# When the last v is loaded, and which engine writes the last pair's block sums, in an attention and expert kernel

## The chip, the cores and the metric

The kernel runs on one core of a Trainium2 chip. A core has TensorE (PE, matrix products), VectorE (DVE), ScalarE (ACT), GpSimd (POOL) and SyncE (SP), which here only issues transfers. The engines run their own instruction streams and meet at semaphores. The metric is the device time of one execution in microseconds (us).

## The reference

Attention with a narrow window and block sums, followed by a top-1 mixture of experts. Eight heads of 64 columns, two batches, 768 tokens; 8 experts.

```python
k_sum = k.reshape(B, H, nb, block, D).max(axis=3)      # block = 32, nb = 24
v_sum = v.reshape(B, H, nb, block, D).mean(axis=3)
scores_l = scale * np.matmul(q, k.transpose(0, 1, 3, 2))
mask_l = np.abs(pos[:, None] - pos[None, :]) < window  # window = 16
scores_s = scale * np.einsum('bhsd,bhnd->bhsn', q, k_sum) + np.log(block)
a = softmax(concat([where(mask_l, scores_l, -1e9), scores_s]))
out = np.matmul(a, np.concatenate([v, v_sum], axis=2))
...
expert_idx = np.argmax(x @ w_gate, axis=1)             # x: 1536 tokens x 512
disp[e, counts[e]] = x[i]                              # up to 384 tokens of each expert, in order
h = np.maximum(np.einsum('ecd,edf->ecf', disp, w1), 0.0)
y = np.einsum('ecf,efd->ecd', h, w2)
out[i] = gate_w[i] * y[expert_idx[i], pos[i]]
```

## The kernel before

Attention goes over eight pairs of heads (pair 0 to 7, `PAIRS`), each in two steps of three tiles of 128 queries (step G of 0 to 15, `STEPS`; step 2p and 2p+1 belong to pair p; `LAST` is 15). For 64 queries a tile `kwin` holds 24 block keys (`SUMS`) and 94 window keys, and `vwin` the values for them: its first 24 rows are block sums, the same 24 for each of the 12 groups of 64 queries (`TILES`), the others come by DMA (`load_windows`, eight transfers a pair). `vwin`, `vn`, `vfold`, `vsum`, `qn` and `kn` have two buffers each, for even and odd pairs.

The way of the block sums: SyncE loads v of a pair (`load_v`, L341) into `vn`; GpSimd adds eight rows to one in three steps (`fold_values`, L530 to L536, three counts of `v_folded`); TensorE multiplies by a matrix of 1/32 (`sum_v`, L1167) into `turn_ps[1]`; ScalarE copies the 24x128 result to `vsum` (`copy_vsum`, L766); GpSimd copies that twelvefold into `vwin` (`spread_vsum`, L543, 24x1536 elements). The values product (`values`, L1214) of the pair's first step waits for it and for the windows.

The order on every engine is the order of the code. SyncE, for p from 2 to 7: k of pair p, v of pair p-1, q of pair p, windows of pair p-1; at p = 7 also the store of the first batch's x (`x_rows`, L428). Behind the loop come v of pair 7, its windows, and, when `first_expert` is known, the first expert's w1 (L148). GpSimd, near the end of attention: block sums of pair 6 into `vwin`, block keys of pair 7 (L384), fold of pair 7, `choose_first` (six small operations, L630 to L636, on `key` and `mark`), the register load of the expert (L157), the gather of its early tokens (`gather`, L161 and three indirect transfers L166 into `xg`), the block sums of pair 7 into `vwin`, then counts. VectorE, step by step: row maxima of the next step (`nmax`, L927), copies of the turned probabilities (`prob_t`, L935), and the division (`guard`, `invert`, `norm`, L953, into `x_tok`); at step 12 six masks of slots `hot` (L1001) stand between copies and division, at step 13 the slots of the early tokens (`early_token`, L995). TensorE's step G: masks and scores of step G+1, turned x of step G-2 (`turn_x`, L1221), block sums of the next pair in odd steps, at step 13 the table of tokens (L1268, behind the division of step 12), turned probabilities (L1198), values (L1214). ScalarE: copy of turned x (`copy_x`, L782), `copy_vsum` in odd steps, exponentials of the next step (`exps`, L775); after those of step 15 the splits of w1 (L799), and then `x_hi` (L812) of the gathered tokens, which TensorE turned (L1286). VectorE's low halves, the logits of the second batch and the choice of its experts follow, and then 18 blocks of up and down products (L1394, L1428) for three experts, TensorE's work without gaps.

Of the kernel before, what the change touches and what calls it, by code (L numbers as in the profile page):

```python
# [13 lines left out]
ACT = mybir.ActivationFunctionType  # L14
# [15 lines left out]
def build(nc, q, k, v, w_gate, w1, w2, out):  # L30
    B, H, S, D = q.shape
# [3 lines left out]
    SUMS = S // BLOCK  # L35
    KEYS = SUMS + LOCAL
    CORE = SUMS + EDGE
    TILES = S // QT
    HP = H // 2
    PAIRS = B * HP  # L40
    STEPS = PAIRS * 2
# [25 lines left out]
    with ExitStack() as top:  # L67
# [103 lines left out]
        with ExitStack() as ctx:  # L171
# [22 lines left out]
            vwin = [sb(f"vwin{i}", [KEYS, TILES, 2, VD]) for i in range(2)]  # L194
# [20 lines left out]
        with ExitStack() as ctx:  # L215
# [116 lines left out]
            def load_q(engine, p):  # L332
                engine.dma_start(qn[p % 2][:], q_h[2 * p:2 * p + 2].rearrange("h (r t) d -> r h (t d)", t=Q_TOK)
                                 ).then_inc(q_loaded[p % 2], 16)
# [5 lines left out]
            def load_v(engine, p):  # L340
                engine.dma_start(vn[p % 2][:].rearrange("r h t d -> r h (t d)"),  # L341
                                 v_h[2 * p:2 * p + 2].rearrange("h (r t) d -> r h (t d)", t=K_TOK)
                                 ).then_inc(vn_loaded[p % 2], 16)
# [61 lines left out]
            @block.sync  # L405
            def _(sp):
                rows = x_rows.rearrange("(n p) d -> p n d", p=P)
                load_q(sp, 0)
                sp.wait_ge(q_loaded[0], 16)
                load_k(sp, 1)  # L410
                load_q(sp, 1)
                load_v(sp, 0)
                sp.wait_ge(zeros_set, ZEROS_FIRST)
                load_windows(sp, 0)
                for p in range(2, PAIRS):
                    sp.wait_ge(k_turned, 2 * p - 2)
                    load_k(sp, p)
                    if p >= 3:
                        sp.wait_ge(v_folded, 3 * p - 8)
                    load_v(sp, p - 1)  # L420
                    sp.wait_ge(q_turned, 2 * p - 2)
                    load_q(sp, p)
                    if p >= 3:
                        sp.wait_ge(pv_done, 2 * p - 4)
                    load_windows(sp, p - 1)
                    if p == PAIRS - 1:
                        sp.wait_ge(normed, STEPS_PER_BATCH)
                        sp.dma_start(rows[:, 0:TB, :], x_tok[0][:]).then_inc(early_x_stored, 16)  # L428
                    if p == 2:
                        sp.dma_start(wg[:, :, 0:E], w_gate.rearrange("(c p) e -> p c e", p=P)).then_inc(wg_loaded, 16)  # L430
                sp.wait_ge(v_folded, 3 * PAIRS - 8)
                load_v(sp, PAIRS - 1)
                sp.wait_ge(pv_done, STEPS - 4)
                load_windows(sp, PAIRS - 1)

                sp.wait_ge(first_ready, 1)
                e = first_of(sp)
                for c in range(DC):
                    load_w1(sp, e, c)
                sp.wait_ge(normed, STEPS - 2)  # L440
                sp.dma_start(rows[:, TB:NT, 0:DM - P], x_tok[1][:, :, 0:DM - P]).then_inc(x_stored, 16)
                for G in (STEPS - 2, LAST):
                    tiles = slice(x_tiles(G)[0], x_tiles(G)[0] + STEP_TILES)
                    mine = slice(tiles.start - TB, tiles.stop - TB)
                    sp.wait_ge(normed, G + 1)
                    sp.dma_start(rows[:, tiles, DM - P:DM], x_tok[1][:, mine, DM - P:DM]).then_inc(x_stored, 16)
                for c in range(W2_PARTS):
                    load_w2(sp, e, c)
                sp.dma_start(out.rearrange("(p z) d -> p z d", p=P), zeros[:].unsqueeze(1).to_broadcast([P, N // P, DM])
                             ).then_inc(out_zeroed, 16)  # L450
                sp.wait_ge(x_stored, 16 * X_STORES)

                sp.wait_ge(list_ready, 1)
                last_place = last_expert(sp)
                with sp.If(last_place > 0):
                    with sp.Fori(1, last_place + 1) as i:
                        e = expert(sp, i)
                        sp.wait_ge(w1_split, i * DC)  # L460
                        for c in range(DC):
                            load_w1(sp, e, c)
                        for c in range(W2_PARTS):
                            sp.wait_ge(w2_split, i * W2_PARTS - W2_PARTS + c + 1)
                            load_w2(sp, e, c)

            @block.gpsimd
            def _(pool):
# [200 lines left out]
                first_served = first_of(pool)  # L669
                pool.wait_ge(early_slots_ready, 1)  # L670
                gather(pool, 0, early_token, first_served, TB * P)
                spread_vsum(PAIRS - 1)

                count_served()
                token_payloads(1)
# [69 lines left out]
            def _(act):  # L745
# [16 lines left out]
                def copy_vsum(p):  # L762
                    act.wait_ge(vsum_done, p + 1)
                    if p >= 2:
                        act.wait_ge(vsum_spread, p - 1)
                    act.activation(vsum[p % 2][:].rearrange("n h d -> n (h d)"), turn_ps[1][0:SUMS, 0:2 * D], ACT.Copy  # L766
                                   ).then_inc(vsum_copied, 1)

                def exps(G, h):
                    act.wait_ge(max_done, 2 * G + h + 1)  # L770
                    if G >= 2:
                        act.wait_ge(probs_turned, 2 * G - 3 + h)
                    bank = score_ps[(2 * G + h) % 3]
                    for i in range(STEP_TILES):
                        last = act.activation(prob[G % 2][h][:, i, :], bank[:, i * KEYS:(i + 1) * KEYS], ACT.Exp,  # L775
                                              bias=nmax[G % 2][:, h, i:i + 1])
                    last.then_inc(exps_done, 1)
# [50 lines left out]
                for G in range(STEPS):  # L828
                    pair, half = divmod(G, 2)
                    if G >= 2:  # L830
                        copy_x(G - 2)
                    if half == 1 and pair + 1 < PAIRS:
                        copy_vsum(pair + 1)
                    if G == LAST:
                        split_w1(0, False, range(DC // 2, DC))
                    if G == 10:
                        copy_lg(0)
                    if G + 1 < STEPS:
                        exps(G + 1, 0)
                        exps(G + 1, 1)  # L840
                    if half == 0 and pair + 2 < PAIRS:
                        copy_odd_k(pair + 2, 0)
                        copy_odd_k(pair + 2, 1)
                    if half == 1 and pair + 2 < PAIRS:
                        copy_q(pair + 2, 0)
                        copy_q(pair + 2, 1)
                    if G == 11:
                        exps_of_logits(0)
                    if G == 14:
                        split_w1(0, False, range(0, DC // 2))  # L850
# [299 lines left out]
            def _(pe):  # L1150
# [159 lines left out]
                for G in range(STEPS):  # L1310
# [64 lines left out]
                    if G == 13:  # L1375
                        pe.wait_ge(early_slots_ready, 1)
                    if G == LAST:
                        pe.wait_ge(vsum_copied, PAIRS)
                        pe.wait_ge(x_copied, LAST - 3)
                        logits_turned(1, range(DC - 2), True)  # L1380
                    values(G)
# [126 lines left out]
```

## Time and profile before

| | |
|---|---|
| median of 3 runs | 211.52 us (210.96 to 212.25) |
| the profiled execution, its own time | 211.55 us |
| its span, first to last instruction | 209.8 us |
| busy, share of the span | TensorE 89%, VectorE 57%, ScalarE 50%, GpSimd 38% |
| chain that ended last, by engine | TensorE 59%, DMA 12%, GpSimd 8%, issue 6%, SyncE's queue 5%, VectorE 5%, ScalarE 2% |
| chain that ended last, by line | y_ps L1428 23%, h_ps L1394 18%, load of v 7%, load of q 5%, out_ps L1214 4% |
| mean granted clock of TensorE | 0.972 of full |

The page gives busy time by engine, then the span in 40 slices with TensorE's granted clock, then the chain of waits from the last instruction back. The chain tells what ended last; a wait on it is worth its length only until the next thing is late. The span is 1.75 us less than the execution's own time.

### The profile page before, as it was taken

The numbers are of one execution on the slowest core, as the hardware profiler recorded it, in microseconds if no ns is written. First come the engines' busy times: TensorE is split into PE (matmuls) and PEld (weight loads), VectorE is DVE, ScalarE is ACT, GpSimd is POOL, SyncE is SP. The second block draws the span as 40 slices with busy tenths as digits, with TensorE's granted clock in tenths as the row PEclk, the third lists the DMA queues.
The fourth block names the chain that finished last, engine by engine and source line by source line (L and its number), as shares of the span: only waits on it lengthen the run. The fifth ranks groups of instructions, "written<-read, shape, count | busy, mean of one in ns | idle before, by whom it ended". The sixth has DMA issues, their size and how long they took to land.

```text
span 209.8 us, 5007 instructions
## 1 busy us (share of the span) xinstructions
PE 187.1 (89%) x1784; PEld 159.5 (76%) x1784; DVE 119.9 (57%) x257; ACT 104.5 (50%) x238; POOL 80.4 (38%) x163
## 2 busy tenths in 40 slices
PE   0587999999999979898899799999999999999960
PEld 0465778787777757687799688899988899998850
DVE  3537997898977995799945690044594005640000
ACT  2356878798776932970534571135492134431110
POOL 6447953857555475500075002145001127100112
PEclk9999999999999995899999999999999999999995
DMA  5799989899897936999999907618420114200111
GB/s 150 192 205 241 233 138 242 161 218 223 172 263 213 279 65 219 333 369 349 405 368 402 357 10 230 273 53 291 157 100 23 40 41 113 82 3 0 50 50 50
DMA packets 35061, 38.62 MB, mean 184 GB/s; under 512 B 20128, under 2 KB 23712, under 8 KB 35040
## 3 DMA queue, kind: packets, MB, share of 16 engines
q1 hardware_dynamic: 33152, 32.44, 55.3%
q0 software_dynamic: 1680, 5.51, 7.4%
q10 hardware_dynamic: 208, 0.39, 0.6%
q8 instruction: 13, 0.21, 0.4%
q14 instruction: 8, 0.07, 0.2%
HBM read 29.68 MB, written 8.65 MB: 183 GB/s over the span
## 4 chain that ended last, share of the span: by engine, by line
PE 59%; DMA 12%; POOL 8%; issue 6%; SPq 5%; DVE 5%; ACT 2%; POOLq 1%; DVEq 0%
PE y_ps L1428 23%; PE h_ps L1394 18%; DMA vn<-in_v 7%; DMA qn<-in_q 5%; PE out_ps L1214 4%; PE prob_ps L1198 2%; PE score_ps L1184 2%; POOL xg L166 2%; PE turn_ps L1154 2%; SPq L352 2%; SPq L351 2%; PE score_ps L1173 2%; PE x_ps L1286 1%; DMA out<-y,scatter_idx 1%; POOL vfold L530 1%
## 5 line engine op out<-in xcount | busy, mean ns | idle before, releaser
L1029 DVE SCALAR_TENSOR_TENSOR h_lo<-h_ps,h_hi 128x384 fp32r<-128x384 f32 x24 | 13.2, 554 | 39.5 <-ACT h_hi L862 39.5
L712 POOL DMA_INDIRECT out<-y,scatter_idx x9 | 9.1, 1007 | 66.4 <-ACT y L871 66.4
L1394 PE MATMUL h_ps<-x_hi,w_hi 128*128 128x384 f32 x96 | 30.7, 340 | 0.8 <-DVE h_lo L1029 0.8
L1394 PE MATMUL h_ps<-x_lo,w_hi 128*128 128x384 f32 x96 | 30.2, 335 | 0.0
L1394 PE MATMUL h_ps<-x_hi,w_lo 128*128 128x384 f32 x96 | 30.1, 336 | 0.0
L1428 PE MATMUL y_ps<-w_hi,h_hi 128*128 128x512 f32 x72 | 28.2, 391 | 0.0
L1428 PE MATMUL y_ps<-w_hi,h_lo 128*128 128x512 f32 x72 | 28.1, 390 | 0.0
L1428 PE MATMUL y_ps<-w_lo,h_hi 128*128 128x512 f32 x72 | 28.1, 390 | 0.0
L775 ACT ACTIVATE prob<-score_ps,nmax 128x118 f32<-128x118 f32 x96 | 25.5, 362 | 3.3 <-DVE nmax L927 3.3
L862 ACT ACTIVATE h_hi<-h_ps 128x384 fp32r<-128x384 f32 x24 | 11.8, 492 | 30.7 <-PE h_ps L1394 30.7
L871 ACT ACTIVATE y<-y_ps,gate_now 128x512 f32<-128x512 f32 x9 | 6.2, 690 | 35.5 <-PE y_ps L1428 35.5
L927 DVE TENSOR_REDUCE nmax<-score_ps 128x3 f32<-128x354 f32 x32 | 15.3, 521 | 6.5 <-PE score_ps L1184 6.0
L753 ACT ACTIVATE qt<-turn_ps 64x384 f32<-64x384 f32 x30 | 15.4, 514 | 7.1 <-PE turn_ps L1154 6.6
L935 DVE COPY prob_t<-prob_ps 118x384 f32<-118x384 f32 x32 | 16.4, 551 | 4.3 <-PE prob_ps L1198 4.2
L1394 PEld LDWEIGHTS h_ps<-x_hi,w_hi 128*128 128x128 f32 x96 | 17.8, 188 | 1.4 <-DVE h_lo L1029 1.1
L1394 PEld LDWEIGHTS h_ps<-x_lo,w_hi 128*128 128x128 f32 x96 | 17.9, 188 | 0.0
L1394 PEld LDWEIGHTS h_ps<-x_hi,w_lo 128*128 128x128 f32 x96 | 17.8, 188 | 0.0
L1214 PE MATMUL out_ps<-vwin,prob_t 118*64 118x65 f32 x384 | 15.4, 232 | 2.4 <-DVE prob_t L935 1.9
L1214 PEld LDWEIGHTS out_ps<-vwin,prob_t 118*64 118x64 f32 x384 | 13.2, 143 | 5.5 <-issue 4.4
L1015 DVE TENSOR_TENSOR w_lo<-w_raw,w_hi 128x1024 fp32r<-128x1024 f32 x12 | 14.7, 1226 | 4.2 <-ACT w_hi L806 4.2
L166 POOL DMA_INDIRECT xg<-x_rows,gather_idx x12 | 14.1, 1178 | 6.1 <-POOL gather_idx L161 3.6
L530 POOL TENSOR_TENSOR vfold<-vn 96x512 f32<-96x512 f32 x8 | 10.2, 1272 | 14.7 <-DMA vn<-in_v 14.7
(187 smaller groups left out, 346.6 us busy)
## 6 DMA issues: line engine op xcount, KB each, us to landing
w_raw<-in_moe_w SPq DMA_DIRECT2D x24, 512.0 KB, 6.3
qn<-in_q SPq DMA_DIRECT2D x8, 384.0 KB, 5.8
vn<-in_v SPq DMA_DIRECT2D x8, 384.0 KB, 5.7
out<-zeros SPq DMA_DIRECT2D x1, 3072.0 KB, 15.8
vwin<-in_v SPq DMA_DIRECT2D x16, 176.0 KB
kn<-in_k SPq DMA_DIRECT2D x7, 384.0 KB, 4.1
x_rows<-x_tok SPq DMA_DIRECT2D x1, 1536.0 KB, 7.1
vwin<-in_v SPq DMA_DIRECT2D x16, 82.5 KB
```

Of the source, the lines that this page charges most:

```text
L166: pool.indirect_dma_start(out=xg[:, j, :], out_offset=None, in_=x_rows[0:rows], in_offset=bass.IndirectOffsetOnAxis(ap=gather_idx[:, j:j + ...
L530: pool.tensor_tensor(f[:], src[:, :, 0:HALF_V, :], src[:, :, HALF_V:, :], ALU.add).then_inc(v_folded, 1)
L753: act.activation(q_tokens(p, head, odd), turned_q(head, odd), ACT.Copy, scale=SCALE).then_inc(q_copied, 1)
L775: last = act.activation(prob[G % 2][h][:, i, :], bank[:, i * KEYS:(i + 1) * KEYS], ACT.Exp, bias=nmax[G % 2][:, h, i:i + 1])
L862: act.activation(h_hi[:, g, :], h_ps[g % 2][:, 0:CAP], ACT.Relu).then_inc(h_hi_done, 1)
L927: dve.tensor_reduce(nmax[G % 2][:, h, :], score_ps[(2 * G + h) % 3][:, 0:UNIT].rearrange("p (u c) -> p u c", c=KEYS), AX.X, ALU.max, negat ...
L935: dve.tensor_copy(prob_t[G % 2][h][:].rearrange("k u q -> k (u q)"), prob_ps[h][0:KEYS, 0:UNIT_T]).then_inc(probs_copied, 1)
L1015: dve.tensor_tensor(w2_lo[:, c * GP:(c + 1) * GP, :], w2_raw[:, c * GP:(c + 1) * GP, :], w2_hi[:, c * GP:(c + 1) * GP, :].bitcast(F32), AL ...
L1029: dve.scalar_tensor_tensor(out=h_lo[:, g, :], in0=h_ps[g % 2][:, 0:CAP], scalar=0.0, in1=h_hi[:, g, :].bitcast(F32), op0=ALU.max, op1=ALU. ...
L1214: last = pe.matmul(out_ps[odd * QT:(odd + 1) * QT, at_column:at_column + VD], prob_t[G % 2][h][:, i, odd * QT:(odd + 1) * QT], vwin[par][: ...
L1394: done = pe.matmul(h_ps[g % 2][:, 0:CAP], a[:, c, g * P:(g + 1) * P], b[:, c, :], start=first and at == 0, stop=last and at == len(order) - 1)
L1428: last = pe.matmul(y_ps[j][:], a[:, g, rows], b[:, g, :], start=g == 0 and k == 0, stop=g == FC - 1 and k == 2)
```

## The change

At p = 7 SyncE asks for v of pair 7 right behind q of pair 7, before the windows of pair 6 and the store of x; the condition (`v_folded` at 16, the first fold step of pair 5, which frees `vn[1]`) is the same number as before. For pair 7 alone, GpSimd's `spread_vsum` and ScalarE's `copy_vsum` are gone; ScalarE copies the sums from `turn_ps[1]` straight into `vwin`, twelvefold, behind the exponentials of step 14. TensorE's wait at the last step, before it writes `turn_ps[1]` again, is for this copy.

```diff
                     load_q(sp, p)
+                    if p == PAIRS - 1:
+                        sp.wait_ge(v_folded, 3 * p - 5)
+                        load_v(sp, p)
                     if p >= 3:
                         sp.wait_ge(pv_done, 2 * p - 4)
                     load_windows(sp, p - 1)
...
-                sp.wait_ge(v_folded, 3 * PAIRS - 8)
-                load_v(sp, PAIRS - 1)
...
                 gather(pool, 0, early_token, first_served, TB * P)
-                spread_vsum(PAIRS - 1)
...
+                def spread_last_vsum():
+                    last = PAIRS - 1
+                    act.wait_ge(vsum_done, last + 1)
+                    act.wait_ge(pv_done, 2 * last - 2)
+                    act.activation(vwin[last % 2][0:SUMS, :, :, 0:D],
+                                   turn_ps[1][0:SUMS, 0:2 * D].rearrange("n (h d) -> n h d", h=2).unsqueeze(1)
+                                   .to_broadcast([SUMS, TILES, 2, D]), ACT.Copy).then_inc(vsum_spread, 1)
...
-                    if half == 1 and pair + 1 < PAIRS:
+                    if half == 1 and pair + 2 < PAIRS:
                         copy_vsum(pair + 1)
...
                         exps(G + 1, 1)
+                    if G == STEPS - 3:
+                        spread_last_vsum()
...
                     if G == LAST:
-                        pe.wait_ge(vsum_copied, PAIRS)
+                        pe.wait_ge(vsum_spread, PAIRS)
```

SyncE's queue from k of pair 7 on, before:

```order
L337 DMA kn<-in_k 96x2x512 [waits k_turned]
L341 DMA vn<-in_v 96x2x512 [waits v_folded]
L333 DMA qn<-in_q 128x2x384 [waits q_turned]
L351 DMA vwin<-in_v 64x11x64 [waits pv_done]
...
L354 DMA vwin<-in_v 15x64
L428 DMA x_rows<-x_tok 128x6x512 [waits normed]
L341 DMA vn<-in_v 96x2x512 [waits v_folded]
L351 DMA vwin<-in_v 64x11x64 [waits pv_done]
```

and after the change:

```order
L337 DMA kn<-in_k 96x2x512 [waits k_turned]
L341 DMA vn<-in_v 96x2x512 [waits v_folded]
L333 DMA qn<-in_q 128x2x384 [waits q_turned]
L341 DMA vn<-in_v 96x2x512 [waits v_folded]
L351 DMA vwin<-in_v 64x11x64 [waits pv_done]
...
L354 DMA vwin<-in_v 15x64
L431 DMA x_rows<-x_tok 128x6x512 [waits normed]
L351 DMA vwin<-in_v 64x11x64 [waits pv_done]
```

The second v load (pair 7) moved past the eight window transfers of pair 6 and the store of x.

ScalarE from the copy of turned x of step 11 on, with the exponentials of step 14 in the middle, before:

```order
L782 ACTIVATE x_t<-turn_ps 128x384 [waits x_turned]
L766 ACTIVATE vsum<-turn_ps 24x128 [waits vsum_spread,vsum_done]
L775 ACTIVATE prob<-score_ps,nmax 128x118 [waits probs_turned,max_done]
L775 ACTIVATE prob<-score_ps,nmax 128x118 x2
L775 ACTIVATE prob<-score_ps,nmax 128x118 [waits probs_turned,max_done]
L775 ACTIVATE prob<-score_ps,nmax 128x118 x2
L782 ACTIVATE x_t<-turn_ps 128x384 [waits x_turned]
```

and after the change:

```order
L790 ACTIVATE x_t<-turn_ps 128x384 [waits x_turned]
L783 ACTIVATE prob<-score_ps,nmax 128x118 [waits probs_turned,max_done]
L783 ACTIVATE prob<-score_ps,nmax 128x118 x2
L783 ACTIVATE prob<-score_ps,nmax 128x118 [waits probs_turned,max_done]
L783 ACTIVATE prob<-score_ps,nmax 128x118 x2
L773 ACTIVATE vwin<-turn_ps 24x24x64 [waits pv_done,vsum_done]
L790 ACTIVATE x_t<-turn_ps 128x384 [waits x_turned]
```

The small copy ahead of the exponentials went, the large one (L773) came behind them, ahead of the copy of turned x of step 12.

## Rows read from the trace of the kernel before

**Rows 1.** Chain that ended last, 60 to 92 us: start us, length us, what.

```profile
65.58 7.98 DMA vn<-in_v
...
76.50 0.41 POOL mark L630
...
78.06 0.19 POOL first_expert L636
...
84.47 1.48 POOL vwin L543
```

**Rows 2.** Timeline of TensorE: start us, us, instructions [idle before <-releaser].

```profile
73.42 0.94 PE L1214 MATMUL out_ps<-vwin,prob_t 118*64 118x65 f32 x24 [0.51 <-DVE prob_t L935]
...
75.58 0.55 PE L1221 MATMUL turn_ps<-ident,x_tok 128*128 128x128 f32 x3
...
77.81 0.61 PE L1268 MATMUL out_ps<-token_payload,hot 128*128 128x16 bf16 x18 [0.79 <-DVE x_tok L953]
...
79.54 1.57 PE L1214 MATMUL out_ps<-vwin,prob_t 118*64 118x65 f32 x24 [0.15 <-DVE prob_t L935]
...
83.31 0.91 PE L1221 MATMUL turn_ps<-ident,x_tok 128*128 128x128 f32 x3
...
86.04 0.92 PE L1214 MATMUL out_ps<-vwin,prob_t 118*64 118x65 f32 x24 [0.55 <-POOL vwin L543]
...
90.80 0.60 PE L1286 MATMUL y_ps<-ident,xg 128*128 128x128 f32 x4
...
92.38 0.38 PE L1221 MATMUL score_ps<-ident,x_tok 128*128 128x128 f32 x2
```

**Rows 3.** VectorE: timeline, then line 1001 from 74.9 to 76.9 us (ns min/median/max).

```profile
73.66 3.20 DVE L1001 TENSOR_SCALAR hot<-slots,position 128x384 bf16<-128x384 int16 x6
...
93.53 0.42 DVE L1095 COPY x_t<-score_ps 128x256 f32<-128x256 f32 x1
...
99.06 1.47 DVE L1001 TENSOR_SCALAR hot<-slots,position 128x384 bf16<-128x384 int16 x6
...
L1001 DVE TENSOR_SCALAR hot<-slots,position x6: 307/414/1362, 73.7 to 76.5; 128x384 bf16<-128x384 int16 x6
```

**Rows 4.** Busy by engine in stretches of 2 us; behind the engines the granted clock.

```profile
core 0: us, PE busy (x) PEld busy (x) DVE busy (x) ACT busy (x) POOL busy (x), PEclk, DMA share, GB/s
18.00:20.00 2.00, 0.97 (x11) 0.79 (x9) 2.00 (x5) 0.82 (x4) 1.89 (x5) 1.00 1.23 270
76.00:78.00 2.00, 0.70 (x12) 0.33 (x11) 1.93 (x7) 0.76 (x2) 1.66 (x6) 1.00 0.04 4
80.00:82.00 2.00, 2.00 (x27) 1.50 (x27) 0.79 (x3) 0.00 (x0) 1.31 (x1) 0.50 0.75 254
```

**Rows 5.** Timeline of SyncE's queue, columns as in rows 2.

```profile
59.68 0.59 SPq L351 DMA_DIRECT2D vwin<-in_v  x1
...
79.27 1.97 SPq L148 DMA_DIRECT2D w_raw<-in_moe_w  x4
```

**Rows 6.** Timeline of GpSimd, columns as in rows 2.

```profile
53.58 1.28 POOL L530 TENSOR_TENSOR vfold<-vn 96x512 f32<-96x512 f32 x1 [1.82 <-DMA vn<-in_v]
...
55.74 0.46 POOL L536 TENSOR_TENSOR vfold<-vfold 96x128 f32<-96x128 f32 x1
...
70.54 0.43 POOL L384 COPY kwin<-ksum 128x288 f32<-128x288 f32 x1
...
79.34 0.19 POOL L161 COPY gather_idx<-early_token 128x3 int32 x1 [1.10 <-DVE early_token L995]
```

**Rows 7.** DMA packets from 66 to 67 us.

```profile
DMA packets 174, 0.35 MB, mean 348 GB/s; under 512 B 12, under 2 KB 12, under 8 KB 173
```

**Rows 8.** Timeline of ScalarE, columns as in rows 2.

```profile
84.25 0.49 ACT L782 ACTIVATE x_t<-turn_ps 128x384 f32<-128x384 f32 x1 [4.42 <-PE turn_ps L1221]
...
86.09 2.04 ACT L799 ACTIVATE w_hi<-w_raw 128x1024 fp32r<-128x1024 f32 x2
...
90.56 0.60 ACT L812 ACTIVATE x_hi<-h_ps 128x512 fp32r<-128x512 f32 x1 [0.15 <-PE h_ps L1286]
```

**Rows 9.** Gather into xg, the two issued from 82 to 84 us: issue to landing.

```profile
DMA to landing us min/median/max: 6.9/7.1/7.3
```

## The prediction

> **What bounds the kernel now.** I read the page's chain of waits, then the chain in order of time between 60 and 92 us, then the timelines of the engines there. The page's slices show that TensorE is busy nearly everywhere except around 76 to 86 us, the last four steps of attention (a step is half a pair of heads; I call them step 12 to 15, and the last pair is pair 7). Three things meet there. The chain enters by the load of the last v, issued at 65.58 behind the windows of pair 6 and the store of x, and in flight for 7.98 us, to 73.56 [rows 1]; GpSimd folds it until 76.50, picks the first expert until 78.25, gathers its tokens, and only then, at 84.47, puts the block sums into the value tiles [rows 1]. TensorE waited 0.55 for that at 86.04 [rows 2]. VectorE's masks of slots (hot) start with the fold, at 73.66, and take 3.20 us for six, where the other six take 1.47 with GpSimd silent [rows 3]. And TensorE, which was busy for 0.70 of the 2 us from 76 to 78, is granted half its clock (1.2 of 2.4 GHz) for what follows [rows 4]: its product with the values takes 1.57 at 79.54 and 0.94 at 73.42 [rows 2].
>
> **The load, and what it is moved past.** In SyncE's order the v load now stands behind q's and ahead of the eight window loads of pair 6, the first of which is issued at 59.68 after a wait for TensorE [rows 5]. It is issued by then without costing that queue anything: its condition, the first fold step of pair 5, was met at 54.86 [rows 6]. The 384 KB pass ahead of the windows on the same queue, about 1.1 us at the load rate of 348 GB/s seen right behind them. That is also the most the windows can be late: their small packets have all but ended by 66 (12 are left in the microsecond from 66) [rows 7], the values that need them begin at 73.42 [rows 2]. Cover 7 us, cost nothing. The store of x follows unchanged.
>
> **The fold.** v is then there before 68, even with the old 7.98 in flight, and GpSimd takes it when it comes to it, behind the key copy that ends at 70.97 [rows 6]: start 71.04, and 2.62 us as for pair 5 (53.58 to 56.20) [rows 6], end 73.66. All of it is over when the hots start at 73.66. The expert's pick took 1.75 us (76.50 to 78.25) [rows 1]; it now ends near 75.4 to 76.6. SyncE's first weight load, 1.02 behind it at 79.27 [rows 1, 5], goes out near 76.7, 2.5 earlier.
>
> **The hots, first term.** One hot took 1362 ns, the shortest 307 [rows 3], and the long one, the first, lay beside the first fold step, 1.28 long for pair 5 [rows 6]. Without the fold six cost 1.47, a gain of 1.73. But the pick's six small operations of about 0.2 us now lie beside them. If every hot waits out one, 1.2 comes back; if none does, nothing. I take 0.5, nearer the free end, as those operations have gaps between them: gain 1.2, ends 0.5 and 1.7. Behind the hots VectorE's chain is closed: the normed x releases the token table at 77.81 [rows 2], then row maxima, early slots, turned probabilities, values of step 13. So values of step 13 start at 78.35 instead of 79.54.
>
> The Trainium skill, "SBUF — State Buffer", section "Who interferes with whom", says that VectorE's two-port operations and GpSimd share a port pair as an exclusive lock, held for a whole instruction, and that the issue order decides who blocks. The 1362 ns agree. Taken strictly, its rule puts each hot behind one small operation; that is the rival "lock" below. No row of this case shows hots beside such small operations.
>
> **The clock, second term.** After the change TensorE finds its block sums ready at 76.1 (no fold to wait for), its token table at 76.6, probabilities to turn behind it and the values at 78.35; of TensorE's 1.3 us of idle time between 76 and 78 some 0.7 stay, my estimate. A stretch with 0.97 busy of 2 us (18 to 20) ran at the full clock [rows 4], so such a gap need not cost it. At full clock the stretch from values to the end of turned x took 2.71 (73.42 to 76.13), at half 4.68 (79.54 to 84.22) [rows 2]: gain 1.97. The turned x of step 12 then ends at 81.05 instead of 84.22.
>
> **The spread.** GpSimd's 1.48 leave; TensorE's 0.55 wait goes. ScalarE gets a copy of 24x1536 from PSUM. Nearest rows: 1024 elements cost 1.02 (two in 2.04), 384 cost 0.49 [rows 8], which makes 0.83 ns each and 1.45 for 1536; allow 1.4 to 2.4. It follows the exponentials of step 14, whose end at 79.83 (4.42 before 84.25) [rows 8] moves by the first term to 78.6. So it ends near 80.1, ahead of the next ScalarE work at 81.05. Cost nothing, unless it lasts over 2.4; values of step 14 are due only near 82.3 (86.04 less both terms and the 0.55). The dropped vsum copy was in idle time: nothing.
>
> **What is late next.** TensorE alone would gain 1.2 + 1.97 + 0.55 = 3.7. But ScalarE ran without a gap from the copy of x at 84.25 over the exponentials and four weight splits up to 90.41, and x_hi waited only 0.15 for TensorE [rows 8]; VectorE's low halves and the choice of experts hang on it. That chain starts with turned x of step 12, so it moves by 1.2 + 1.97 = 3.2, and the last 0.5 of TensorE is lost. The weights: the fourth split started about 10.1 after the first load's issue; it would now start 9.5 after, with the queue empty at the start. I count no wait. The gather: its third part was issued at 83.46, 1.01 ahead of the spread, and took 6.9 [rows 1, 9], landing at 90.36, 0.44 before its turn at 90.80 [rows 2]. It waits for the early slots and for GpSimd's register load behind the pick (the index copy at 79.34) [rows 6], so its issue moves by only 1.35, but the weight loads beside it start 2.5 earlier, so I take its landing 2.5 earlier.
>
> Behind that the expert chain is TensorE's and VectorE's own and moves as a whole. **Sum**: 211.55 of the profiled execution (span 209.8 and 1.75 around it) less 3.2 gives 208.35, I say 208.4. The median of 211.52 is the same to 0.03, and the forecast is one for it too.
>
> **Rivals.**
> Lock: the hots wait for every small operation; first term 0.5, total 2.5, 209.1. For it: the 1362 ns; against: gaps between those operations.
> Gather: its flight does not shorten. Landing at 89.0, the last turn starts 1.8 earlier than 90.80; VectorE had 0.77 between the end of the turned x (92.76) and its copy at 93.53 [rows 2, 3]. Gain 2.6, 209.0. For it: 0.44 us of slack now.
> Clock falls all the same: the second term is nil. ScalarE's chain moves 1.2, 210.35. For it: some idle time stays; against: two waits of TensorE go.
> Slower: the copy on ScalarE reads one 128-element block twelve times, in 24 runs of 64. Were the start-up of an operation (0.17 by the two prices above) paid per run, it would be 24 x 0.22 = 5.4 us, ending at 84.0. ScalarE's next work is 2.95 late, which leaves 0.25 of the gain, and TensorE idles from about 81.7 to 84, which loses the clock for as long as now (6.8 us, some 2.2 of it on the path): 213.5. It decides from 5 us on. Against: VectorE's and GpSimd's copies with such views cost no more than plain ones of their size, GpSimd's own spread 1.48.
> Not what it says: v is not what the fold waits for, or the fold gains and the choice of expert waits elsewhere. 211.5. Against: the chain names the v load.
>
> **Numbers.** Forecast 60%, lock 10%, gather 8%, clock 14%, slower 5%, no effect 3%. Forecast's own range 207.7 to 209.1. The range 207.7 to 210.5 takes in the first four and leaves about 1 in 10 out. A measurement can tell about 0.5% (1.06 us, 210.46) from no change; half of the clock case lies on either side, so faster is 85%, no change 10%, slower 5%.
>
> **What would show it.** v's landing before 68 and the fold from 71.0; six hots in 1.5 to 2.6 us; a full clock from 76 to 86; the ScalarE copy of 1.45 at 78.6; TensorE's values of step 14 near 82.3; ScalarE without a gap into x_hi near 87.3. A gap of TensorE in front of the gathered tokens above 1 us would say that the gather rules. A granted clock of 0.5 after 78 us kills the second term.

## The result, and the profile of the changed kernel

| | before | changed |
|---|---|---|
| median of the runs timed in turn | 212.56 us (210.85 to 214.30) | 210.91 us (209.01 to 215.31) |
| profiled execution, its span, its mean granted clock | 211.55, 209.8, 0.972 | 210.52, 208.8, 0.981 |

The ratio is 0.9907, with a 95% interval of 0.9878 to 0.9935: about 2.0 us faster by the ratio, and 1.0 by the two profiled executions. The forecast was 3.2 us. Some executions of every kernel are disturbed, that is some per cent longer at a lower clock whatever the kernel: they are left out of every ratio here but not of the medians in this table, and of the profiles only that of e9 is one.

First the part of the steps that came as forecast, TensorE's timeline of the changed kernel (start us, us, instructions, idle before):

```profile
77.93 0.94 PE L1224 MATMUL out_ps<-vwin,prob_t 118*64 118x65 f32 x24 [0.41 <-DVE prob_t L945]
...
80.09 0.55 PE L1231 MATMUL turn_ps<-ident,x_tok 128*128 128x128 f32 x3
...
81.80 0.94 PE L1224 MATMUL out_ps<-vwin,prob_t 118*64 118x65 f32 x24 [0.51 <-DVE prob_t L945]
...
84.80 0.92 PE L1224 MATMUL out_ps<-vwin,prob_t 118*64 118x65 f32 x24
87.12 0.66 PE L1296 MATMUL h_ps<-ident,xg 128*128 128x128 f32 x4 [1.40 <-DMA xg<-x_rows,gather_idx]
88.14 0.95 PE L1296 MATMUL x_ps<-ident,xg 128*128 128x128 f32 x4 [0.37 <-DMA xg<-x_rows,gather_idx]
89.33 1.11 PE L1296 MATMUL y_ps<-ident,xg 128*128 128x128 f32 x4 [0.23 <-DMA xg<-x_rows,gather_idx]
90.37 1.08 PE L1444 MATMUL turn_ps<-x_t,wg 128*32 128x256 f32 x6
```

Against [rows 2]: the values of step 13 start 1.61 us earlier and take 0.94 instead of 1.57, the values of step 14 start 4.24 earlier (86.04 to 81.80), with no wait for the block sums. The gathered tokens are another matter: TensorE waits 1.40, 0.37 and 0.23 us for the three parts, and the turn of the last one starts only 1.47 earlier (90.80 to 89.33). It also takes 1.11 us where it took 0.60.

GpSimd and VectorE, the same view:

```profile
70.73 1.27 POOL L531 TENSOR_TENSOR vfold<-vn 96x512 f32<-96x512 f32 x1
...
72.89 0.45 POOL L537 TENSOR_TENSOR vfold<-vfold 96x128 f32<-96x128 f32 x1
...
73.98 1.00 POOL L635 TENSOR_TENSOR place<-place 1x4 f32<-1x4 f32 x3
75.07 0.18 POOL L637 TENSOR_SCALAR first_expert<-place 1x1 int32<-1x1 f32 x1
...
81.56 1.00 POOL L166 DMA_INDIRECT xg<-x_rows,gather_idx  x1 [0.30 <-issue]
```

```profile
73.47 1.47 DVE L1011 TENSOR_SCALAR hot<-slots,position 128x384 bf16<-128x384 int16 x6
```

The load of v, issued at 57.12, was in flight for 6.2 us, so the fold starts when GpSimd comes to it, and the expert is picked at 75.25 instead of 78.25. Six hots take the 1.47 us they take with GpSimd silent [rows 3], though the pick runs beside them.

ScalarE and SyncE's queue:

```profile
77.81 1.43 ACT L773 ACTIVATE vwin<-turn_ps 24x1536 f32<-24x1536 f32 x1
80.67 0.49 ACT L790 ACTIVATE x_t<-turn_ps 128x384 f32<-128x384 f32 x1 [1.44 <-PE turn_ps L1231]
...
86.26 1.06 ACT L807 ACTIVATE w_hi<-w_raw 128x1024 fp32r<-128x1024 f32 x1 [0.23 <-DMA w_raw<-in_moe_w]
87.81 0.60 ACT L820 ACTIVATE x_hi<-h_ps 128x512 fp32r<-128x512 f32 x1 [0.49 <-PE h_ps L1296]
...
90.48 0.60 ACT L820 ACTIVATE x_hi<-y_ps 128x512 fp32r<-128x512 f32 x1 [0.75 <-PE y_ps L1296]
```

```profile
57.12 0.47 SPq L341 DMA_DIRECT2D vn<-in_v  x1
...
76.27 1.95 SPq L148 DMA_DIRECT2D w_raw<-in_moe_w  x4
79.93 0.38 SPq L442 DMA_DIRECT2D x_rows<-x_tok  x1
83.80 3.33 SPq L447 DMA_DIRECT2D x_rows<-x_tok  x2
87.23 2.30 SPq L152 DMA_DIRECT2D w_raw<-in_moe_w  x4
```

The spread on ScalarE took 1.43 us and lay in idle time, 1.44 us of which were left behind it. The chain that was to be late next, ScalarE's four weight splits, ends at 87.32, with 0.23 us of waiting for the fourth load, yet x_hi now waits for TensorE each time. In the chain that ended last the gather's third part has come in, and the load of v of pair 7 is gone:

```profile
81.56 7.73 DMA xg<-x_rows,gather_idx
...
89.33 1.11 PE y_ps L1296 x4
...
92.46 0.42 DVE x_t L1105
```

Busy time in stretches, columns as in [rows 4] (the granted clock stands behind the five engines, then the transfer engines' busy share and GB/s):

```profile
84.00:86.00 2.00, 1.72 (x36) 1.03 (x30) 1.97 (x5) 1.96 (x3) 0.00 (x0) 1.00 1.02 371
86.00:88.00 2.00, 0.66 (x4) 0.42 (x4) 0.71 (x2) 1.28 (x3) 0.00 (x0) 1.00 1.02 390
88.00:90.00 2.00, 1.62 (x7) 1.23 (x8) 0.93 (x2) 1.01 (x2) 0.00 (x0) 0.59 1.09 375
90.00:92.00 2.00, 2.00 (x13) 0.86 (x12) 1.59 (x2) 0.98 (x2) 0.00 (x0) 0.56 1.09 388
92.00:94.00 2.00, 2.00 (x20) 2.00 (x18) 1.54 (x3) 0.66 (x2) 0.00 (x0) 1.00 1.07 395
```

Two things are new. The transfer engines are busy without a pause from 84 us on. And TensorE, busy for 0.66 us of the two from 86 to 88 while it waited for the gather, is then granted about half its clock (1.2 of 2.4 GHz) until about 92. VectorE's copy of the last x_t starts at 92.46, where it was 93.53: 1.07 us earlier, and that is the 1.03 of the whole.

### The profile page after: what moved, and what is told of

Its sections match the earlier page's. It is cut to its first block, busy times and chain, and to the rows that moved or that the text cites. A ratio compares the mean times of both kernels' runs of the same rounds, so it can differ in the third digit from the quotient of the medians.

```text
span 208.8 us, 5005 instructions
## 1 busy us (share of the span) xinstructions
PE 188.1 (90%) x1784; PEld 159.9 (77%) x1784; DVE 118.4 (57%) x257; ACT 105.6 (51%) x238; POOL 78.1 (37%) x162
## 4 chain that ended last, share of the span: by engine, by line
PE 76%; DMA 9%; DVE 7%; issue 3%; ACT 1%; POOL 1%; SPq 0%; POOLq 0%; DVEq 0%
PE y_ps L1438 24%; PE h_ps L1404 21%; PE score_ps L1194 5%; PE out_ps L1224 5%; DMA qn<-in_q 4%; PE prob_ps L1208 4%; DMA xg<-x_rows,gather_idx 4%; PE score_ps L1183 3%; PE turn_ps L1231 3%; PE turn_ps L1171 2%; PE turn_ps L1164 2%; PE x_ps L1296 1%; DMA out<-y,scatter_idx 1%; PE turn_ps L1177 1%; DVE w_lo L1025 1%
## 5 line engine op out<-in xcount | busy, mean ns | idle before, releaser
L1224 PE MATMUL out_ps<-vwin,prob_t 118*64 118x65 f32 x384 | 14.8, 226 | 1.4 <-DVE prob_t L945 1.4
L1224 PEld LDWEIGHTS out_ps<-vwin,prob_t 118*64 118x64 f32 x384 | 12.6, 137 | 4.1 <-issue 2.9
L166 POOL DMA_INDIRECT xg<-x_rows,gather_idx x12 | 13.5, 1123 | 6.1 <-issue 3.5
L1438 PEld LDWEIGHTS y_ps<-w_hi,h_lo 128*128 128x128 f32 x72 | 13.5, 188 | 2.8
```

The source lines that it names most:

```text
L166: pool.indirect_dma_start(out=xg[:, j, :], out_offset=None, in_=x_rows[0:rows], in_offset=bass.IndirectOffsetOnAxis(ap=gather_idx[:, j:j + ...
L1224: last = pe.matmul(out_ps[odd * QT:(odd + 1) * QT, at_column:at_column + VD], prob_t[G % 2][h][:, i, odd * QT:(odd + 1) * QT], vwin[par][: ...
L1438: last = pe.matmul(y_ps[j][:], a[:, g, rows], b[:, g, :], start=g == 0 and k == 0, stop=g == FC - 1 and k == 2)
```

## The experiments

**My theory.** The attention part gained over 4 us. The gather did not follow, so the theory goes, because its data share the transfer engines with what SyncE issues behind the weights (the 1.15 MB store of x at 79.93, the small stores, w2), and all of that is released by the same attention steps and comes earlier too. TensorE's wait for it costs once as a wait, and once more where the clock falls behind it. **Rivals**: the gather's flight is its own latency; ScalarE's chain or the weights rule; the two parts of the change don't both matter.

| run | ratio to before, 95% interval | profiled span, clock |
|---|---|---|
| changed kernel | 0.9907 [0.9878, 0.9935] | 208.8, 0.981 |
| the same again (r1) | 0.9915 [0.9870, 0.9960] | 208.4, 0.989 |
| v early alone (e1) | 0.9977 [0.9940, 1.0014] | 209.7, 0.988 |
| spread alone (e2) | 0.9983 [0.9949, 1.0017] | 210.8, 0.974 |
| kernel before, store held (e8) | 0.9989 [0.9949, 1.0029] | 210.1, 0.995 |
| store and all behind it held (e3) | 0.9842 [0.9799, 0.9885] | 207.8, 0.996 |
| the same again (r2) | 0.9798 [0.9749, 0.9848] | 207.5, 0.991 |
| w2 and zeros held (e4) | 0.9872 [0.9826, 0.9918] | 208.7, 0.990 |
| w2 ahead of the store (e9) | 0.9904 [0.9859, 0.9948] | 212.4, 0.970 |
| filler, too long (e5) | 1.0002 [0.9975, 1.0029] | 210.4, 0.991 |
| filler, fitting (e7) | 0.9879 [0.9833, 0.9926] | 208.4, 0.990 |
| held, long filler (e6) | 0.9925 [0.9899, 0.9951] | 208.2, 0.990 |
| held, small filler (e10) | 0.9792 [0.9743, 0.9842] | 207.2, 0.988 |

Edits are against the changed kernel, but for e8.

**e1, the load of v moved and the spread left on GpSimd.**

```diff
                 gather(pool, 0, early_token, first_served, TB * P)
+                spread_vsum(PAIRS - 1)
...
-                    if half == 1 and pair + 2 < PAIRS:
+                    if half == 1 and pair + 1 < PAIRS:
                         copy_vsum(pair + 1)
...
-                    if G == STEPS - 3:
-                        spread_last_vsum()
```

> Only the first part of the change: v of pair 7 is asked for behind q of pair 7; its block sums still go over ScalarE's small copy and GpSimd's spread behind the gather's issue. Theory (from step 14 on the gather's landing sets the end): the fold starts near 71, the masks take 1.5 us, the clock stays full at 78; the spread ends near 84 us and the values of step 14 start there, 2.3 us later than in the changed kernel, but the gathered tokens land no earlier for that, and little is lost: ratio 0.991 to 0.994. Rival (the move to ScalarE carries the gain, as in my sum of TensorE's path): 2.3 us worse than the change, ratio 1.000 or above.

Measured 0.9977. TensorE of this run:

```profile
78.19 0.94 PE L1223 MATMUL out_ps<-vwin,prob_t 118*64 118x65 f32 x24 [0.41 <-DVE prob_t L944]
...
84.39 1.02 PE L1223 MATMUL out_ps<-vwin,prob_t 118*64 118x65 f32 x24 [2.84 <-POOL vwin L544]
...
90.71 0.60 PE L1295 MATMUL y_ps<-ident,xg 128*128 128x128 f32 x4
```

The values of step 13 are as early as in the changed kernel, but the spread behind the gather's three issues ends at 84.30, and TensorE waits 2.84 us for it. The 0.55 of [rows 2] was only what was left of this wait while TensorE was late itself. The run's theory (ratio 0.991 to 0.994, as the gather sets the end) missed: no turn of a gathered part waited, and the whole interval lies above that of the changed kernel. Behind the wait of 2.84 the granted clock was 0.50 from 86 to 88 us, a price which that theory had not counted. The rival's 1.000 lies inside the interval, near its upper end.

**e2, the spread moved and v left where it was.**

```diff
-                    if p == PAIRS - 1:
-                        sp.wait_ge(v_folded, 3 * p - 5)
-                        load_v(sp, p)
...
+                sp.wait_ge(v_folded, 3 * PAIRS - 8)
+                load_v(sp, PAIRS - 1)
                 sp.wait_ge(pv_done, STEPS - 4)
                 load_windows(sp, PAIRS - 1)
```

> Only the second part: ScalarE spreads the last block sums from PSUM, v of pair 7 is loaded as in the kernel before, behind the windows of pair 6 and the store of x. Theory (ScalarE's chain behind turned x of step 12 was the bound, and the clock falls as before): fold from 73.6, hots 3.2 us, granted clock 0.5 after 78.7; values of step 14 up to 0.55 us earlier, ratio 0.997 to 1.000. Rival (TensorE's wait of 0.55 was worth its length or more): 0.996 or less.

Measured 0.9983. The fold starts at 74.64, six hots take 3.18 us, the values of step 13 start at 80.54 and take 1.57 at half the clock; those of step 14, at 86.60, wait for no spread. The gather's third part flew for 7.9 us here and TensorE waited 0.68 for it. So it is 0.2% and 0.2% alone, neither clear of nothing, and 0.9% together: each part alone leaves the other's wait in place.

**e8, the kernel before with the hold of e3.**

> The kernel before, with SyncE waiting for the first gather before the 1.15 MB store of x and everything behind it. Theory (before the change ScalarE's chain was the bound and the gather landed 0.44 us ahead of its use): the third part lands 1.5 to 2.5 us earlier than 90.4 and nothing else moves, ratio 0.998 to 1.002. Rival (the gather was already the bound before): ratio 0.994 or less.

Measured 0.9989, as by the theory, but not on its way: the third part flew for 6.6 us, from 83.73, and landed at 90.3, no earlier than the 90.36 of the kernel before, where 1.5 to 2.5 earlier was expected. In this profiled execution the clock did not fall at 78 us, which answers a question that I had not put. TensorE and the stretch:

```profile
79.83 0.94 PE L1216 MATMUL out_ps<-vwin,prob_t 118*64 118x65 f32 x24 [0.41 <-DVE prob_t L937]
...
86.31 0.92 PE L1216 MATMUL out_ps<-vwin,prob_t 118*64 118x65 f32 x24 [3.12 <-POOL vwin L545]
```

```profile
84.00:86.00 2.00, 0.00 (x0) 0.00 (x0) 0.01 (x1) 2.00 (x5) 1.99 (x2) 1.00 0.98 360
```

With the clock full, TensorE arrives 3.12 us ahead of GpSimd's spread, and the span is no shorter (210.1). In the kernel before, the lost clock was hidden behind that spread; by this it is worth something (1.97 us by the forecast's rows) only once the spread is on ScalarE.

**e3 and r2, the store of x and everything behind it on SyncE held until the gather has landed**, and **r1, the changed kernel again beside it.**

```diff
+                for j in range(CJ):
+                    sp.wait_ge(x_gathered[j], 16)
                 sp.wait_ge(normed, STEPS - 2)
                 sp.dma_start(rows[:, TB:NT, 0:DM - P], x_tok[1][:, :, 0:DM - P]).then_inc(x_stored, 16)
```

> The changed kernel, with SyncE waiting for all three parts of the first gather before the 1.15 MB store of x (L442) and everything behind it. Theory (the gather shares the transfer engines with that store): the third part lands near 85.5 to 86.5 instead of 89.3 us, TensorE waits under 0.5 us for it, the clock stays at full between 86 and 92, the choice of experts ends 3.2 to 3.7 us earlier than in the kernel before; ratio to before 0.980 to 0.985, against 0.991 of the change. Rival (an indirect gather's flight is its own latency, whatever else runs): 7.7 us of flight as now, landing near 89.3, same time as the change, 0.991. Second rival (the held transfers are late afterwards): SyncE's held loads reach the second gather or the w2 splits, and the gain is lost again near 100 to 117 us.

> The changed kernel with the 1.15 MB store of x and all that SyncE issues behind it held until the three parts of the gather have landed. Theory (that traffic is what the gather pays for): ratio to the kernel before 0.982 to 0.987 and below that of the changed kernel by 0.4 to 0.9%, flights of 6.2 to 7.0 us, no wait over 1 us in front of the gathered tokens, clock full from 80 to 92 us. Rival (the earlier gain was the chip's scatter): the ratio is that of the changed kernel, 0.988 to 0.994.

> The changed kernel once more, beside the one that holds the store back, on the same chip. Both theories: ratio to the kernel before 0.988 to 0.994 (0.9907 measured), third part of the gather landing near 89.3 us with a flight of 7 to 8 us, TensorE waiting over 1 us for the gather's first part, its clock below 0.7 in the stretch 88 to 90 us unless the waits happen to be shorter.

Measured 0.9842 and 0.9798, r1 0.9915. TensorE in r2, one stretch, and the three flights (issue to landing, shortest, middle, longest):

```profile
86.66 0.66 PE L1298 MATMUL h_ps<-ident,xg 128*128 128x128 f32 x4 [0.46 <-DMA xg<-x_rows,gather_idx]
87.65 0.66 PE L1298 MATMUL x_ps<-ident,xg 128*128 128x128 f32 x4 [0.33 <-DMA xg<-x_rows,gather_idx]
88.31 0.66 PE L1298 MATMUL y_ps<-ident,xg 128*128 128x128 f32 x4
```

```profile
86.00:88.00 2.00, 1.21 (x15) 0.84 (x12) 1.17 (x4) 1.08 (x2) 0.00 (x0) 1.00 0.13 49
```

```profile
DMA to landing us min/median/max: 6.2/6.9/7.5
```

The transfer engines are nearly idle from 86 us, the last turn starts at 88.31, a full 1.7 us ahead of r1's (90.03), and the two profiled spans differ by 0.9. The rest goes where the next wait stands: ScalarE waits for the fourth load of w1, by which the chain that ended last now enters, and VectorE's copy of x_t starts at 91.21, against 92.09 in r1.

```profile
87.29 1.06 ACT L809 ACTIVATE w_hi<-w_raw 128x1024 fp32r<-128x1024 f32 x1 [0.92 <-DMA w_raw<-in_moe_w]
```

Of the undisturbed executions, taken on one chip, r1 has a median of 210.11 us and r2 of 208.00, more apart than the two spans: r1's profile is of its median execution, r2's of the longest of its six (209.24). In r1's profile TensorE waited 2.43 us in all for the gather, against 2.00 in the changed kernel's, but the clock stayed full. Without the fall and without filler, VectorE's copy of x_t came 2.06 us after the last turn began (90.03 to 92.09).

```profile
88.87 0.66 PE L1296 MATMUL x_ps<-ident,xg 128*128 128x128 f32 x4 [1.66 <-DMA xg<-x_rows,gather_idx]
90.03 0.66 PE L1296 MATMUL y_ps<-ident,xg 128*128 128x128 f32 x4 [0.50 <-DMA xg<-x_rows,gather_idx]
```

Of the 25 undisturbed executions of the changed kernel, 9 had a mean granted clock of 0.988 or more, as r1's profile, and a median of 209.6 us; 16 had 0.984 or less, as the first profile, and a median of 211.0. All 12 of the held version had 0.990 or more, with a median of 208.4. The gap between the two profiles (0.989 and 0.981) is what one such fall makes: two stretches of 2 us at 0.59 and 0.56 lower the mean over 208.8 us by 0.008. The mean clock doesn't say where it fell, so this is a reading and no proof, but by it the wait costs twice: always as a wait, and in two executions of three by some 1.4 us more, with the clock.

Two things in the expectations missed. The third part landed at 88.5 in e3 and 88.2 in r2, not at 85.5 to 86.5, and the copy of x_t, just ahead of the choice of experts, came 2.1 and 2.3 us earlier than in the kernel before, not 3.2 to 3.7. And r1's clock did not fall. The second rival of e3, that the held transfers are late afterwards, took the gain from neither run: both ratios are below that of the changed kernel.

**e4, only w2 and the zeros held.** The same wait, ahead of `load_w2(sp, e, c)` and not of the store.

> The changed kernel, with SyncE waiting for the first gather only before the four w2 loads and the store of zeros. They were issued from 87.2 us, 2.1 us before the third part landed. Theory (the 1.15 MB store is the one that takes the bandwidth): third part at most 0.5 us earlier, 88.8 to 89.3; ratio 0.988 to 0.991. Rival (w2 is what takes it): landing before 88.3, ratio 0.986 or less.

Measured 0.9872, just below what the theory had (0.988 to 0.991), with flights of 7.4, 7.8 and 8.2 us and waits of 0.38, 1.74 and 0.28: the landings are those of r1. The interval overlaps the changed kernel's. So holding w2 alone leaves the flight as it is; the stores of x ahead of it must wait too. Which of them counts, the 1.15 MB one or the two small ones (83.80 in the changed kernel, 88.01 before), no run separates. In e1 the large one went out beside the gather (80.19), the small ones only at 86.46 and w2 at 91.37, and the third part flew for 6.8 us.

**e9, w2 loaded ahead of the store.**

```diff
+                for c in range(W2_PARTS):
+                    load_w2(sp, e, c)
                 sp.wait_ge(normed, STEPS - 2)
...
-                for c in range(W2_PARTS):
-                    load_w2(sp, e, c)
```

> The changed kernel with the four loads of w2 issued ahead of the store of x, right behind those of w1. The queue then has transfers without a break from 76 us on, all the time that the gather flies. Theory (traffic on the transfer engines sets the flight): the third part lands 1 to 4 us later than the 89.3 us of the changed kernel, TensorE waits 2 to 5 us for the gather in all and its clock falls there; ratio to the kernel before 0.996 to 1.015. Rival (the flight is the gather's own latency, as its own descriptors take it): flights stay at 7.7 to 8.4 us, ratio 0.988 to 0.994.

Measured 0.9904, with flights of 7.6, 8.1 and 7.9 us. The theory's expectation was wrong here, and the rival's number came. What the queues sent while the third part flew (q1 is SyncE's, q0 the gather's; packets, MB, share of 16 engines) shows why. In the kernel before, from 83.5 to 90.4 us:

```profile
q1 hardware_dynamic: 604, 1.52, 62.0%
q0 software_dynamic: 240, 0.79, 31.6%
```

in the changed kernel, from 81.6 to 89.3:

```profile
q1 hardware_dynamic: 1074, 1.94, 73.1%
q0 software_dynamic: 240, 0.79, 27.3%
```

in this run, from 81.9 to 89.8:

```profile
q1 hardware_dynamic: 956, 2.18, 75.4%
q0 software_dynamic: 240, 0.79, 25.6%
```

and in r2, from 82.0 to 88.3:

```profile
q0 software_dynamic: 240, 0.79, 31.8%
q1 hardware_dynamic: 209, 0.72, 29.3%
```

The 0.79 MB are the rows of all three parts: nearly all of them move late in the third part's flight, from 84 to 88 us in the changed kernel.

```profile
q0 software_dynamic: 232, 0.76, 51.1%
q1 hardware_dynamic: 474, 0.74, 49.3%
```

The same rows were there after 6.9 us beside 1.52 MB of SyncE's, 7.7 beside 1.94, 7.9 beside 2.18. In the changed kernel the two queues already share the engines' time half and half while the gather's rows move; w2 ahead of the store leaves that as it is (48.2% and 52.8% in the same four microseconds). What counts is whether the other queue has something to send, not how much waits behind it. The Trainium skill, "DMA: Bandwidth & Descriptors", section "Queues, rings and completion order", says that each transfer engine goes round-robin between the queues it has work for, a packet at a time; the trace agrees in that the gather's queue has 48 to 51% of the engines' time whichever load stands in the other, and in r2, where the other fell to 19.2% in the microsecond from 84, it has 74.4%. The rival holds in part: with the store held the third part still took 6.2 us. But w1's loads flew beside it in r2 too, until 86 us, so the 1.5 us between the two are what the held transfers cost, and not all that the other queue costs. The changed kernel's last gather, issued at 176.30 us, long after the last load of weights was issued, shows how little may be its own:

```profile
DMA to landing us min/median/max: 3.6/3.6/3.6
```

**e5 and e7, unused products in TensorE's wait for the gather**, to keep it busy: e5 with 4, 1 and 1 of 512 columns ahead of the three parts, e7 with 5, 1 and 1 of 128.

```diff
+                def busy(bank, count):
+                    for _ in range(count):
+                        pe.matmul(bank[:, 0:P], ident[:], x_t[0][:, 0, 0:P], start=True, stop=True)
...
+                        busy(banks[j], fill[j])
```

> The changed kernel, with TensorE doing four, one and one unused 128x512 products ahead of the turns of the three gathered parts, where it waited 1.40, 0.37 and 0.23 us. Their results are overwritten. Theory (the clock's fall at 88 us is a consequence of that wait and costs about 1 us behind it): clock full from 86 to 94, turned x ends 1.0 us earlier for the same landing of the gather, span 0.8 to 1.0 us less than the change, ratio 0.986 to 0.988. Rival (clock falls anyway, or what it costs is hidden by VectorE): span and ratio as the change, 0.991.

> As the warm run before, but with products of 128 columns, five, one and one, since one of 512 columns took 0.86 us and the seven of them lay on the path. These take about 0.22 each, so 1.1 us of the 1.40 that TensorE waits, 0.2 and 0.2 of the other two waits. Theory (the clock's fall behind the wait costs 1 us): granted clock full from 86 to 94, ratio 0.986 to 0.988. Rival (clock falls anyway, or VectorE's work hides it): 0.990 to 0.992.

e5 measured 1.0002, as its filler was mis-sized: one 512-column product cost 0.86 us, four took 86.02 to 89.56, and the first gathered part had to wait. It says nothing of the clock's price. All its 12 executions had a mean granted clock of 0.990 or more. e7 measured 0.9879 (expected as by the theory), TensorE:

```profile
86.44 1.38 PE L1294 MATMUL h_ps<-x_t,ident 128*128 128x128 f32 x10
...
89.96 0.66 PE L1301 MATMUL y_ps<-ident,xg 128*128 128x128 f32 x4
```

VectorE's copy of x_t starts at 92.04, so 2.08 us after the last turn began, against 3.13 in the changed kernel (89.33 to 92.46): the clock's fall cost 1.05 us of its profiled execution. The interval of the ratio, [0.9833, 0.9926], still overlaps the changed kernel's, so that size rests on the two traces, on r1's (2.06 us with the clock full and no filler), and on the executions sorted by clock. That filler keeps the clock is better borne out: all 6 executions of e7 had 0.989 or more, against 9 of 25 of the changed kernel.

**e6 and e10, store held and filler added**: e6 with 2, 1 and 1 of 512 columns, e10 with 3 and 1 of 128 ahead of the second and third part.

> Both edits: SyncE holds the store until the gather has landed, and TensorE does two, one and one unused products ahead of the turns. Theory: landing as in the run with the hold alone, clock full with certainty; ratio 0.979 to 0.984, no better than the hold alone if its clock stayed full. Rival (independent gains): 1 us below the hold alone.

> The held-back version with three unused 128-column products ahead of the second part of the gathered tokens and one ahead of the third (0.2 us each, in TensorE's waits for them). Theory: where the clock stays full with the store held back, there is nothing left for filler to win: ratio 0.982 to 0.987, the same as the held-back version within 0.3%, clock full from 80 to 92 us in both. Rival (part of the held-back version's runs still lose the clock): this one is lower by 0.3 to 0.6%.

e6 measured 0.9925: its products lie on the path (TensorE is late by them, the gather is there). e10 measured 0.9792, r2 beside it 0.9798: with the store held the clock is full already, and filler has nothing to win. The held version without filler is the one to keep. It beats both kernels: a median of 208.00 us against 210.11 and 211.89 of the undisturbed executions on one chip.

## Why the prediction was wrong

**What held.** The load of v past the windows cost nothing (fold 70.73 to 73.34; forecast 71.04 to 73.66). The hots took 1.47 us, so the first term was 1.61, at the free end of 0.5 to 1.7, where I had taken 1.2. The granted clock was 1.00 in every stretch from 76 to 88 us and the turned x of step 12 came at 80.09 to 80.64 (forecast end 81.05). The spread on ScalarE took 1.43 (forecast 1.45), in idle time. The values of step 14 started at 81.80 (forecast 82.3), the gain there 4.2 (forecast 3.7). "Lock", "clock falls all the same" (as it was meant, at 78 us), "slower" and "not what it says" are out.

**The step that failed** is the gather in "What is late next": "so I take its landing 2.5 earlier". It came 1.07 earlier. The issue moved by more than I had said (83.46 to 81.56, 1.90 for 1.35), but the flight grew from 6.9 to 7.7 us [rows 9]. I had let it move with the weight loads beside it, and those did go out 3.0 earlier (79.27 to 76.27). But what stands behind them hangs on the same faster steps of attention and came earlier too: the large store of x by 2.2 us (82.15 to 79.93), the small ones and w2 by 4.2 (88.01 to 83.80, 91.46 to 87.23). r2 shows the flight that the assumption needed: 81.56 + 6.2 is 87.8, which is 90.36 less 2.5. The held version's ratios, 0.9842 and 0.9798, are at and below the forecast's 0.985 (208.35 by 211.55), while its two profiled spans are 2.0 and 2.3 us under that of the kernel before and not 3.2, as w1's fourth load is then late, a wait that I had counted as none.

That these transfers lengthen the flight is shown for the changed kernel: 7.5 to 7.9 us in the six runs where they fly beside it, 5.5 to 6.3 in the four that hold them. Why it was 6.9 in the kernel before is not: e2 issues the gather and the stores at nearly the same distances and took 7.9.

**Its second half** was that no term stood for TensorE's wait in front of the gather. The values of step 15 were done at 85.72 and the first part landed at 87.04: a wait of 1.40 us in a place where there had been none, and the clock fell behind it. 1.05 us, by e7 and r1, is its price in the profiled execution.

**The rival "gather"** named what would rule, with a landing at 89.0 (measured 89.3), and gave 209.0 for it with a chance of 8%. That the landing fits so well is luck: the issue moved by 0.55 us more than it reckoned and the flight, which it left at 6.9, grew by 0.8. The chance was too low: the profile showed 0.44 us of slack against a path that was to move by 3.7. Its price missed the same clock: 1.07 + 1.05 = 2.1 us, of the 2.6 that it reckoned, would have come at the full clock, and 0.3 of the rest is the landing. A gap above 1 us in front of the gathered tokens was named as the sign that the gather rules, and that is the 1.40.

**The second term** needs a correction of its reasons. In the kernel before, e8's execution had the full clock and gained nothing, since GpSimd's spread then stood in the way for 3.12 us. The 1.97 us and the 0.55 were not two independent terms: they are one stretch with two causes that cover each other, and only the two edits together free it, as e1 and e2 show. For the sum this did no harm, as the change has both.

The lock rule of the Trainium skill that the prediction weighed ("SBUF — State Buffer", "Who interferes with whom") did not show on VectorE's side here: 1.47 us for six hots beside the pick, the same as beside a silent GpSimd. GpSimd's three small operations on the place took 1.00 us, where the kernel with the late pick had 0.71 (e8). If anyone waited there it was GpSimd, and of the engines' work only SyncE's weight loads hang on it.

## What to carry to other kernels

When a stage is made faster, ask of every transfer that ends at the next stage what else its release lets onto the transfer engines, and give it a landing of its own instead of moving it along. Stores and loads that nobody awaits soon belong behind the gather that the tensor engine awaits: here one wait on the issuing queue was worth about as much as the change itself (0.7% and 1.2% more, against 0.9%). Two waits that end near each other must be removed together before either is priced, and a wait that is moved onto the tensor engine can cost its clock as well.

## What the runs showed of the hardware that I had not expected

- The third part's flight was 7.5 to 7.9 us beside a full second queue, whatever that carried (changed kernel, r1, e4, e5, e7, e9), and 5.5 to 6.3 with the transfers behind w1 held (e6, e10, r2, e3). With the small stores and w2 some microseconds later (e1) it was 6.8. While the rows moved beside a full second queue, each of the two queues had about half the engines' time (51.1% and 49.3% in the changed kernel). The first part, with w1's loads beside it in both, took 7.5 in r2 and 7.3 in r1.
- The clock did not fall each time after the same wait: r1 waited 0.27, 1.66 and 0.50 us for the gather and kept it, the changed kernel's profiled execution waited 1.40, 0.37 and 0.23 and lost it. In the kernel before it fell at 78 us in one profile and not in another. What decides between them these runs don't show.
- An unused fp32 product of 128x512 cost TensorE 0.86 us, one of 128 columns 0.24 (five from 86.44 to the gathered part at 87.66).
